# Separate early and late key and query buffers in a chunked gated-attention kernel

**Profiler page.** One profiled execution on the slowest core, in us unless ns is written; L12 is line 12 of the kernel. 1 busy time (PEld: TensorE's weight loads), 2 busy tenths in 40 slices (PEclk: granted clock), 3 DMA queues, 4 the chain that ended last, 5 costly groups with the idle time before them and its releaser, 6 DMA issues.

```text
span 543.8 us, 20211 instructions
## 1 busy us (share of the span) xinstructions
PE 466.1 (86%) x8612; PEld 417.1 (77%) x8612; DVE 384.2 (71%) x637; ACT 235.1 (43%) x461; POOL 48.8 (9%) x98
## 2 busy tenths in 40 slices
PE   2687779777869778868799889999999999999996
PEld 2676768666758767767333489999999999999996
DVE  5786777777678778764533499787777777777873
ACT  1133444443434434455302466454544544544541
POOL 1301222222121212200000000000000000000000
PEclk9997675876786767777999989999999999999999
DMA  7526354555453544518999700010100100100101
GB/s 161 131 60 154 84 127 121 129 129 129 108 135 90 135 104 114 130 48 268 390 374 398 279 1 0 1 59 1 46 12 0 59 0 0 58 0 0 58 1 58
DMA packets 50045, 56.44 MB, mean 104 GB/s; under 512 B 28336, under 2 KB 41904, under 8 KB 49584
## 3 DMA queue, kind: packets, MB, share of 16 engines
q1 hardware_dynamic: 49968, 55.29, 34.6%
HBM read 50.56 MB, written 4.72 MB: 102 GB/s over the span
## 4 chain that ended last, share of the span: by engine, by line
PE 59%; issue 18%; DVE 8%; DMA 6%; SPq 5%; POOL 1%; ACT 1%; DVEq 0%; POOLq 0%; ACTq 0%
PE ps L661 13%; PE ps L662 12%; PE ps L663 12%; PE ps L370 8%; DVE QK L887 4%; PE ps L644 4%; DMA wo_sb<-in_moe_w_out 3%; SPq L281 3%; DMA al<-in_alpha 2%; SPq L274 2%; PE ps L585 2%; PE ps L460 2%; PE ps L441 2%; PE ps L395 1%; PE ps L430 1%
## 5 line engine op out<-in xcount | busy, mean ns | idle before, releaser
L661 PE MATMUL ps<-whi,ghi 128*128 128x384 f32 x384 | 129.7, 338 | 2.2 <-DVE glo L1192 2.2
L662 PE MATMUL ps<-wlo,ghi 128*128 128x384 f32 x384 | 129.7, 338 | 0.0
L663 PE MATMUL ps<-whi,glo 128*128 128x384 f32 x384 | 129.1, 336 | 0.0
L370 PE MATMUL ps<-QK 48*64 48x64 f32 (+2 forms) x3072 | 80.7, 267 | 23.6 <-DVE QK L887 12.1
L370 PEld LDWEIGHTS ps<-QK 48*64 48x64 f32 (+1 forms) x3072 | 70.7, 177 | 35.0 <-DVE QK L887 19.9
L846 ACT ACTIVATE e_sb<-ps 128x512 f32<-128x512 f32 x96 | 57.5, 600 | 90.2 <-PE ps L644 90.2
L887 DVE TENSOR_TENSOR QK<-QK,T 128x768 f32<-128x768 f32 (+1 forms) x80 | 72.3, 910 | 20.9 <-PE ps L370 19.0
L661 PEld LDWEIGHTS ps<-whi,ghi 128*128 128x128 f32 x384 | 72.6, 189 | 3.6 <-issue 3.4
L662 PEld LDWEIGHTS ps<-wlo,ghi 128*128 128x128 f32 x384 | 72.5, 189 | 3.6
L663 PEld LDWEIGHTS ps<-whi,glo 128*128 128x128 f32 x384 | 72.6, 189 | 0.0
L1180 DVE SCALAR_TENSOR_TENSOR g_sb<-ps,e_sb 128x512 f32<-128x512 f32 x96 | 66.4, 692 | 3.3
(11 more groups left out here) (114 smaller groups left out, 524.3 us busy)
## 6 DMA issues: line engine op xcount, KB each, us to landing
w1a<-in_moe_w SPq DMA_DIRECT2D x16, 512.0 KB, 4.7
al<-in_alpha SPq DMA_DIRECT2D x32, 144.0 KB, 3.1
qr<-in_q SPq DMA_DIRECT2D x32, 144.0 KB, 3.7
kr<-in_k SPq DMA_DIRECT2D x32, 144.0 KB, 3.4
v_sb<-in_v SPq DMA_DIRECT2D x64, 72.0 KB, 2.8
w2a<-in_moe_w SPq DMA_DIRECT2D x4, 1152.0 KB, 13.1
w2b<-in_moe_w SPq DMA_DIRECT2D x3, 1536.0 KB, 16.4
out_y<-o_sb SPq DMA_DIRECT2D x6, 768.0 KB, 3.5
```

The lines of the kernel that those rows point to most:

```text
L370: mm = pe.matmul(ps[p * C:p * C + m, bank + h, x:x + n * HALF], keys[h * HB:h * HB + D, c * C:c * C + m], halves(queries, h, c, L, n)[:, : ...
L661: pe.matmul(ps[:, a, 0:DM], g_h, whi[:, f, :], start=(f == 0), stop=False)
L662: pe.matmul(ps[:, a, 0:DM], g_h, wlo[:, f, :], start=False, stop=False)
L663: mm = pe.matmul(ps[:, a, 0:DM], g_l, whi[:, f, :], start=False, stop=(f == FT - 1))
```

**Timings so far.**

| what | value |
| --- | --- |
| median of 3 runs | 548.44 us |
| profiled execution | 545.73 us (span 543.8 us) |
| TensorE matmul busy | 466.1 us (86%) |
| VectorE busy | 384.2 us (71%) |
| ScalarE busy | 235.1 us (43%) |
| GpSimd busy | 48.8 us (9%) |

**Reference program.**

```python
for t in range(S):
    state = alpha[:, :, t, :, None] * state + np.einsum('bhd,bhe->bhde', k[:, :, t], v[:, :, t])
    y[:, :, t] = np.einsum('bhd,bhde->bhe', q[:, :, t], state)
...
logits = x @ phi                      # 3072 x 384 tokens, 32 slots
...                                   # slots mixed by softmax, w1, relu, w2, mixed back
h = x @ w_in                          # 384 -> 2048
g = np.where(h > 0.0, h, alpha * (np.exp(np.minimum(h, 0.0)) - 1.0))
return (g @ w_out).astype(np.float32)
```

**Patch.** There is one early buffer (QE, KE) and one late buffer (QL, KL). Level 4 on VectorE reads the early and writes the late buffer, and ScalarE copies the half that level 4 doesn't touch (copy_on). ScalarE also copies the scores into sc_out (scores_on). The intra products of a pair move from the end of its turn to the next turn, ahead of the inter products; round 0 moves to the turn of round 1, and the first queries too. ScalarE's order is new. TensorE's program is still written out turn by turn.

```diff
+        QE, KE, QL, KL, q_raw = (QK_all[:, x, :] for x in range(5))
+        sc_out = att("sc_out", [P, 2, CC, C])
...
@@ SyncE
-                if not (isinstance(j, int) and j < 0):
-                    sp.wait_ge(intra_mm, j + 1)
-                    load_v(E)
+                if j >= 1:
+                    sp.wait_ge(intra_mm, j)
+                    load_v(j)
...
@@ TensorE
-                if has_l:
-                    round4(L, par)
-                round1(E, 1 - par)
-                if has_p:
-                    inter(j - 1)
+                if has_e:
+                    round0(E)
+                if has_l:
+                    round4(L)
+                if has_e:
+                    round1(E)
+                if has_p:
+                    intra(last)
+                    inter(last)
...
                 if has_l:
                     outer_products(L)
-                if has_n:
-                    round0(N)
-                if has_l:
-                    intra(L, par)
...
@@ ScalarE
+            def copy_on(i):
+                act.wait_ge(qk_early, 2 * i + 2)
+                later(act, tr_mm, i)
+                later(act, q_last, i)
+                later(act, qf_even, i)
+                src, dst = (QK_flat[:, x * S:x * S + 2 * (S + 8)].rearrange("p (w m l) -> p w m l", w=2, l=8)[:, :, 0:S // 8:2, :] for x in (0, 2))
+                nc.scalar.copy(dst, src).then_inc(qk_copy, 1)
+            def scores_on(i, par):
+                act.wait_ge(p_late, 2 * i + 2)
+                later(act, intra_mm, i)
+                later(act, p_last, 2 * i)
+                nc.scalar.copy(sc_out[:].rearrange("p h c n -> p (h c n)"), sc[par][:].rearrange("p h c n -> p (h c n)")).then_inc(sc_copy, 1)
...
+                if has_l:
+                    copy_on(L)
                 if has_e:
-                    odd_keys(j + 1, 1 - par)
+                    odd_keys(E)
                 if has_p:
-                    outputs(j - 1)
-                if has_l:
-                    even_queries(j, par)
-                    last_scores(j, par)
-                    states(j, par)
+                    states(last)
                 if has_n:
-                    odd_queries(j + 2)
+                    odd_queries(N)
+                if has_l:
+                    spread_decay(L, par)
+                    scores_on(L, par)
+                if has_p:
+                    outputs(last)
+                if has_l:
+                    last_scores(L)
+                    even_queries(L)
+                    keys_out(L)
...
@@ VectorE
                 dve.wait_ge(totals, TOTALS * i + 3)
                 dve.wait_ge(qk_early, 2 * i + 2)
-                dve.wait_ge(r_early, 4 * i + 4)
-                scale_both(QK[par], T[par][2], 8).then_inc(qk_late, 1)
+                later(dve, tr_mm, i)
+                later(dve, qf_even, i)
+                later(dve, q_last, i)
+                scale_both(T[par][2], 8, 2, 0).then_inc(qk_late, 1)
...
                 if has_l:
+                    level4(L, par)
                     pick3(L, par)
-                    level4(L, par)
                 if has_e:
...
+                        first_keys(E)
+                        first_queries(E, 1 - par)
+                    diagonal(E, 1 - par)
                 if has_p:
-                    scan(j - 1)
-                if has_e:
-                    diagonal(E, 1 - par)
+                    scan(last)
...
-                if has_n:
-                    first_queries(N, par)
```

More of the change, by code:

```diff
@@ L124, in build @@
         QK_all = kq("QK", [P, 5, S])
[L125 to L128, removed]
+        QK_flat = QK_all[:].rearrange("p w s -> p (w s)")
+        QE, KE, QL, KL, q_raw = (QK_all[:, x, :] for x in range(5))
         LATE_OFF = KQ_OFF + 16 * S
@@ L218, in build @@
         k_odd, q_odd, k_first, q_first = sem("k_odd"), sem("q_odd"), sem("k_first"), sem("q_first")
-        qk_early, qk_late = sem("qk_early"), sem("qk_late")
+        qk_early, qk_late, qk_copy, sc_copy = sem("qk_early"), sem("qk_late"), sem("qk_copy"), sem("sc_copy")
         k_last, q_last, qf_even = sem("k_last"), sem("q_last"), sem("qf_even")
@@ L321, in _ @@
             load_w1(NP - 1)
-            sp.wait_ge(intra_mm, NP - 1)
-            load_v(NP - 1)
+            for i in (NP - 2, NP - 1):
+                sp.wait_ge(intra_mm, i)
+                load_v(i)
             sp.dma_start(w1a[:, NP:N1A, :], w1_d[:, NP:N1A, :]).then_inc(w1a_ld, 16)
@@ L380, in round0, with round1 @@
                 score_round(R0_BANK, kr, qr, 1, 0, r_early)
-            def round1(i, par):
-                pe.wait_ge(k_first, i + 1)
+            def round1(i):
                 pe.wait_ge(k_odd, i + 1)
-                pe.wait_ge(q_odd, i + 1)
-                pe.wait_ge(q_first, 2 * i + 2)
                 pe.wait_ge(p_early, 4 * i + 1)
-                both = QK_all[:, 2 * par:5:4 - 2 * par, :]
+                both = QK_all[:, 0:5:4, :]
                 for cp in range(CC):
@@ L395, in round1, with round2, round3, round4 @@
                             mm = pe.matmul(ps[p * C:p * C + C, R1_BANK + h, cp * C:cp * C + C],
-                                           K[par][h * HB:h * HB + D, c * C:c * C + C], q2, start=True, stop=True)
+                                           KE[h * HB:h * HB + D, c * C:c * C + C], q2, start=True, stop=True)
                 mm.then_inc(r_early, 1)
-            def round2(i, par):
-                pe.wait_ge(qk_early, 2 * i + 1)
+            def round2(i):
                 pe.wait_ge(p_early, 4 * i + 3)
-                score_round(R2_BANK, K[par], Q[par], 4, 1, r_early)
-            def round3(i, par):
+                score_round(R2_BANK, KE, QE, 4, 1, r_early)
+            def round3(i):
                 pe.wait_ge(qk_early, 2 * i + 2)
                 later(pe, p_last, 2 * i)
-                score_round(R3_BANK, K[par], Q[par], 8, 1, r_early)
-            def round4(i, par):
-                pe.wait_ge(qk_late, 2 * i + 1)
+                score_round(R3_BANK, KE, QE, 8, 1, r_early)
+            def round4(i):
+                pe.wait_ge(qk_copy, i + 1)
                 pe.wait_ge(p_late, 2 * i + 1)
-                score_round(R4_BANK, K[par], Q[par], 16, 1, r_late)
-            def round5(i, par):
+                score_round(R4_BANK, KL, QL, 16, 1, r_late)
+            def round5(i):
                 pe.wait_ge(qk_late, 2 * i + 2)
-                pe.wait_ge(p_late, 2 * i + 2)
-                score_round(R5_BANK, K[par], Q[par], 32, 1, r_late, HALF, 1)
-            def keys_back(i, par):
+                score_round(R5_BANK, KL, QL, 32, 1, r_late, HALF, 1)
+            def keys_back(i):
                 if isinstance(i, int) and i == 0:
@@ L429, in keys_back @@
                 for cp in range(CC):
-                    mm = pe.transpose(ps[:, KT_BANK + cp // 4, (cp % 4) * P:(cp % 4 + 1) * P], K[par][:, cp * P:(cp + 1) * P], id_sb[:])
+                    mm = pe.transpose(ps[:, KT_BANK + cp // 4, (cp % 4) * P:(cp % 4 + 1) * P], KL[:, cp * P:(cp + 1) * P], id_sb[:])
                 mm.then_inc(tr_mm, 1)
@@ L451, in y_at, with intra @@
                 return ps[r:r + C, Y_BANK + 2 * h + p, cp * D:cp * D + D]
-            def intra(i, par):
-                pe.wait_ge(p_late, 2 * i + 2)
-                pe.wait_ge(p_last, 2 * i + 2)
+            def intra(i):
                 pe.wait_ge(kv_ev, 2 * i + 2)
@@ L459, in intra @@
                     for h, p in QUARTERS:
-                        mm = pe.matmul(y_at(h, p, cp), sc[par][p * C:p * C + C, h, cp, :], v_sb[p * C:p * C + C, cp, h * D:h * D + D],
+                        mm = pe.matmul(y_at(h, p, cp), sc_out[p * C:p * C + C, h, cp, :], v_sb[p * C:p * C + C, cp, h * D:h * D + D],
                                        start=(cp == 0), stop=(cp == 0 and p == 0), skip_group_check=True)
@@ L467, in inter @@
                 pe.wait_ge(st_done, i + 1)
-                pe.wait_ge(q_last, i + 1)
-                pe.wait_ge(qf_even, i + 1)
                 for cp in range(CC):
@@ L476, in inter, with body @@
                 mm.then_inc(y_mm, 1)
-            def body(j, par, has_p=True, has_l=True, has_n=True):
-                L, E, N = j, j + 1, j + 2
+            def body(j, has_p=True, has_l=True, has_e=True):
+                L, E, last = j, j + 1, j - 1
+                if has_e:
+                    round0(E)
                 if has_l:
-                    round4(L, par)
-                round1(E, 1 - par)
+                    round4(L)
+                if has_e:
+                    round1(E)
                 if has_p:
-                    inter(j - 1)
+                    intra(last)
+                    inter(last)
                 if has_l:
-                    round5(L, par)
-                round2(E, 1 - par)
+                    round5(L)
+                if has_e:
+                    round2(E)
                 if has_l:
-                    keys_back(L, par)
-                round3(E, 1 - par)
```

(139 more changed lines are left out.)

**After the run.** The edit cost 1.1% of the run time.

The kernel took 555.09 us (median of 4 runs, 552.7 to 557.49) against 548.25 us before; the ratio is 1.011, with a 95% interval of 1.0064 to 1.0157. It became slower by 1.1%.

What follows compares the result with a forecast made beforehand. It took a loop through the loads to bound the attention stage; a new loop of 14.9 us, less about 0.4, gave 14.5 us a turn, 7.5 us more over 15 turns: 556 us, range 538 to 571.

Steps and rivals of the forecast that it cites:

- The main cause: ScalarE takes the raw queries before the outputs, in the turn their load is issued, so the outputs wait for that load.
- The sum: Attention stage: a new loop of 14.5 us a turn, half a microsecond more than now, making 7.5 us over 15 turns.
- the added-up 14.9: New loop's length in us, from loads through ScalarE and key transposes to VectorE, before about 0.4 us was taken off.
- the loop's terms: Loads 7.0 us; ScalarE's raw queries and decay about 0.6 each, scores 0.8, outputs 1.65; key transposes 1.5; VectorE about 2.7.
- a loop through the loads: Attention stage before the change: alpha issue to first use of the queries takes 7.0 us and bounds the 14.0 us turn.
- The one wait of 2.4 us: VectorE idle 2.4 us before first use of the queries in one turn, read as a sign of the load loop.
- the way by the outputs: From the queries' load through ScalarE's outputs (1.65 us) to the key transposes (1.5 us), then VectorE's level 4.

**Why the time was forecast right, and one step of it was wrong.**

**The main cause was the one forecast.** The change makes ScalarE copy the raw queries of the pair after next ahead of the outputs, in the very turn in which their load is issued. From 60 to 228 us ScalarE stood 65.6 us for that load, and TensorE's key transposes stood 13.8 us for the outputs behind it. With that one copy moved to the end of ScalarE's turn and the same work done, the kernel took 539.13 us instead of 555.09; with only the load of the queries issued ahead of the two others it took 540.6 us, and TensorE's wait of 13.8 us for the outputs fell to 0.9; with both it took 539.31 us. The kernel before ran about 2 us faster beside these runs than beside the kernel after, so the wait costs 12 to 14 us: the whole loss of 7 us and about as much again.

**The sum was right by its difference.** It foresaw a turn half a microsecond longer; from the first to the last scan the turn went from 14.53 to 15.03 us. Both levels were half a microsecond too low in the forecast (14.0 and 14.5): twelve scans in a window of 168 us were taken for twelve turns, where 217.9 us by 15 turns is what the first and last scan give; and 0.4 us were taken off the added-up 14.9 for a faster load or transposes at the full clock, which did not come: the load took longer, and the transposes took 1.51 us. That these two errors cancel is luck; the terms as added up were nearly the turn. Of the loop's terms, in a turn of 15.6 us that was read, the loads took 7.4 us (7.0 forecast), ScalarE 3.5 to the start of the transposes (3.7), the transposes and the step to level 4 1.7 (1.5), and VectorE up to the next load 3.0 (2.7). A further 2.5 us came from a later first scan, which the forecast had left out.

**The step that failed is what bound the kernel before.** The prediction said: "What bounds the stage is a loop through the loads". With the values loaded a turn later, which takes 3 us of issue out of that loop, the kernel before took 544.27 us beside 546.22, a ratio of 0.9954 (0.9921 to 0.9988), where I had reckoned 2 to 4% for such a loop. VectorE's waits for the load, 15.9 us in 168, went to nothing, and almost none of that reached the time. By the rows, what filled the stage is TensorE. In these two rows (the stretch of 168 us; busy time and count of PE, PEld, DVE, ACT and POOL, granted clock, DMA share, GB/s), the kernel before has

```profile
60.00:228.00 168.00, 134.52 (x4968) 121.61 (x4963) 125.43 (x185) 69.93 (x149) 35.23 (x68) 0.73 0.46 116
```

and the kernel after

```profile
60.00:228.00 168.00, 126.47 (x4697) 114.28 (x4698) 119.90 (x176) 83.80 (x158) 38.79 (x65) 0.70 0.46 113
```

Before, TensorE was busy 134.5 us and paused 24.8 us for nothing that the profile shows (14.1 us of it at the rounds 0 and 2 to 5, the rest at round 1 and the products); its waits for VectorE and ScalarE were 7.9 us. Together that is 167.2 us of the 168. With the values loaded later the same sum is 127.6, 32.6 and 6.7 us, or 166.9: the pauses had grown by about what the work had shrunk. The loop through the loads did touch TensorE: of the 24.8 us, two pauses of together 0.9 us end where VectorE starts the first queries, so they were waits for that load. No run shortened TensorE's own work, so this is read from the rows and not shown by a run. The one wait of 2.4 us that had been read in one turn was no measure of the stage: an idle VectorE in front of a load costs little while TensorE has work.

**What the change was worth without the wait.** It took TensorE's waits for VectorE from 7.0 to 1.1 us in 168 us; part of that is the slack of a slower turn, it seems, for with the load of the queries issued first they were 2.2 us and with both cures 4.1. With the wait for the load cured it ran at 539 to 541 us beside 546: about 1.2% faster than the kernel before (ratio 0.9878, 0.9812 to 0.9944, with the load first; 0.9879, 0.981 to 0.9949, with both). The later load of the values, which is part of the change, gave the kernel before 0.5% by itself, so not all of this need be the buffers'. The gain was there, and the order of one copy cost about twice as much.

**The added copies cost by their place.** With the decay and the copied scores moved into ScalarE's wait ahead of the raw queries, the kernel took 543.57 us, 11.5 us less (about 9 beside the kernel before), for the same work. With the scores only moved behind the outputs it took 555.42 us: level 4 on VectorE, which follows the transposes, then waited for ScalarE's copy of the even queries instead, at the end of ScalarE's run. The forecast had named only the way by the outputs; the other way, through the end of ScalarE's run, was as long.

**Early issue, late wait.** The Trainium skill, page "DMA: Bandwidth & Descriptors", section "Rules for kernel authors", says to issue a DMA early and wait on its semaphore late. The runs agree: issuing this load earlier or using it later is worth 12 to 14 us here, and doing both is worth no more than one.

**What to carry to other kernels.**

An engine that works in program order turns one early wait into a wait for all that stands behind it. When an operation that waits for a load is moved, look at who waits for the operations after it, and close the loop to the next issue of that load; here it was 15.6 us in a stage whose engines needed less. Put such an operation last in its turn, where its wait holds up nothing. And before one way through a loop is shortened, look for a second of the same length.

**What the runs showed that I had not expected.**

TensorE makes pauses that no other engine explains, and they fall at multiples of 128 matmuls. In the kernel after, weight loads between two pauses, in order of time:

```profile
132.84 0.99 PEld L458 LDWEIGHTS ps<-v_sb,sc_out 64*64 64x64 f32 x33 [1.49 <-issue]
...
134.05 1.35 PEld L470 LDWEIGHTS ps<-st,qf 48*64 48x64 f32 x44 [0.22 <-PE ps L458]
...
135.50 1.07 PEld L370 LDWEIGHTS ps<-QK 48*32 48x32 f32 x51
...
138.13 1.36 PEld L370 LDWEIGHTS ps<-QK 48*64 48x64 f32 x45 [1.56 <-issue]
```

33 + 44 + 51 is 128, after which the engine stood 1.56 us although nothing that the profile shows held it; other pauses stand 126 to 128 matmuls apart, or two or three times as many. Together with its weight loads that is 256 instructions. The profile's instruction queue moved 1.03 MB in 63 packets, 16 KB each, so I take the pauses for fetches of TensorE's program. The packets' times in the traces bear this out. From 60 to 228 us 37 packets start in the kernel after, one for each 127 of the 4697 matmuls recorded. There, 16 weight loads that wait for no semaphore start over 0.7 us behind the one before them, and each does so 1.3 to 1.7 us after the end of a packet; in the kernel before it is 21, at 1.2 to 1.7 us. No run here took the pauses away. The Trainium skill, page "Runtime: NRT & Kernel Launch", section "Instruction fetch mechanics", gives a block of 256 instructions and calls the cost of crossing one mostly hidden. The block agrees with the spacing; the cost does not: the pauses for which the profile shows no releaser took 27.4 us of 168 us on TensorE after the change and 24.8 us before, 0.9 of them for a load.
